# Votes of a digit search: a VectorE reduction over turned 32x32 blocks in place of a TensorE matmul

### What is the reference?

```python
def _moe2_ref(x, w_gate, w1, w2):          # x 3072x512, 8 experts
    cap = N // E
    logits = x @ w_gate
    order = np.argsort(-logits.flatten())
    for idx in order:
        tok, e = int(idx) // E, int(idx) % E
        if assigned[tok] >= 0 or counts[e] >= cap:
            continue
        assigned[tok] = e
        counts[e] += 1
    for e in range(E):
        mask = assigned == e
        out[mask] = np.maximum(x[mask] @ w1[e], 0.0) @ w2[e]
    return out

# reference: x = attention(q, k, v); x = s * relu(x @ w_in)**2 + b, times w_out; _moe2_ref(x)
```

### Which lines change?

The vote matmul is gone, with its weights `unit16`, its memsets on GpSimd, its PSUM slice and the two semaphores of the way there and back. VectorE writes its tests into `full`, 32 partitions high (a 63-way digit in two parts side by side), and one `tensor_reduce` with `apply_transpose=True`, which reads each test value 32 times over, sums over the partitions and leaves each expert's digit on all 32 partitions. Four operations then write the digit times its unit, added to the digits before, into the four bands of 32 partitions of `votes`. The list of the round before, which TensorE made behind the sixth vote, now stands between the sixth count's wait and its first matmul.

```diff
--- before.py
+++ after.py
@@ -84,20 +84,20 @@
 WAY_AT = [sum(WAYS[:k]) for k in range(PASSES + 1)]
 HIGH_BITS, LOW_BITS = -65536, 65535
 
+BAND = 32
 PLACES = 32
 GROUPS = CAP // PLACES
 PACK = P // PLACES
 
 
 ROUND_AT, ROUND = 11, 50
-COUNT_AT, VOTE_AT = [0, 6, 13, 20, 26, 32], [3, 9, 16, 23, 28, 34]
+COUNT_AT = [0, 6, 13, 20, 26, 32]
 RANK_AT = 38
 ROUTE = {}
 for _r in range(EXPERTS - 1):
     _at = ROUND_AT + _r * ROUND
     for _k in range(PASSES):
         ROUTE[_at + COUNT_AT[_k]] = ("count", _r, _k)
-        ROUTE[_at + VOTE_AT[_k]] = ("vote", _r, _k)
     ROUTE[_at + RANK_AT] = ("rank", _r, 0)
 ROUTE[_at + RANK_AT + 6] = ("rank", EXPERTS - 1, 0)
 ROUTE[_at + RANK_AT + 13] = ("list", EXPERTS - 2, 0)
@@ -220,7 +220,6 @@
         put = region(C + 16 * KB, 16 * KB)
         x2 = put("x2", [P, OUT_STAGE, DM])
         late_hot = put("late_hot", [P, P])
-        unit16 = put("unit16", [P, PASSES, P], BF16)
         masked, same = put("masked", [P, TILES, EXPERTS]), put("same", [P, TILES, EXPERTS])
         chosen16, owner16 = put("chosen16", [P, TILES, EXPERTS], BF16), put("owner16", [P, TILES, EXPERTS], BF16)
         top, choice = put("top", [P, TILES]), put("choice", [P, TILES])
@@ -228,7 +227,8 @@
         key = put("key", [P, TILES])
         floor, ceiling = put("floor", [P, 1]), put("ceiling", [P, 1])
         alive, picked = put("alive", [P, EXPERTS]), put("picked", [P, 1])
-        short, full16 = put("short", [P, EXPERTS]), put("full16", [P, EXPERTS], BF16)
+        short, full = put("short", [P, EXPERTS]), put("full", [BAND, 3 * EXPERTS])
+        digit, votes = put("digit", [BAND, 2 * EXPERTS]), [put(f"votes{i}", [P, EXPERTS]) for i in range(2)]
         room, left, owned = put("room", [P, EXPERTS]), put("left", [P, EXPERTS]), put("owned", [P, EXPERTS])
         expert_cap, closing = put("expert_cap", [P, EXPERTS]), put("closing", [P, EXPERTS])
         token_cap, owner, fresh = put("token_cap", [P, TILES]), put("owner", [P, TILES]), put("fresh", [P, TILES])
@@ -275,7 +275,6 @@
         count_ps, owned_ps = bank[4][:, 0:P // 32 * EXPERTS], bank[5][:, 0:TILES * EXPERTS]
         list_ps = bank[4][:, 300:300 + PACK * 2 * GROUPS]
         rank_ps, total_ps = bank[5][:, 0:2 * TILES], bank[5][:, 2 * TILES:4 * TILES]
-        vote_ps = bank[5][:, 200:200 + EXPERTS]
         ways_ps = bank[5][:, 256:256 + WAY_AT[PASSES]]
         turn_ps = bank[3:6]
 
@@ -326,7 +325,7 @@
         table_done, att_decay_made, q_decay_made = sem("table_done"), sem("att_decay_made"), sem("q_decay_made")
         turned_in = [sem(f"turned_in{c}") for c in range(QUADS)]
         zeroed, ones_filled = sem("zeroed"), sem("ones_filled")
-        consts_cast, units_filled = sem("consts_cast"), sem("units_filled")
+        consts_cast = sem("consts_cast")
         piece_in = [sem(f"piece_in{i}") for i in range(STAGE)]
         piece_hi, piece_lo = sem("piece_hi"), sem("piece_lo")
         att_in = {n_: [sem(f"{n_}_in{i}") for i in range(4)] for n_ in ("qT", "kT", "kin", "vin")}
@@ -347,7 +346,7 @@
         down_done, rows_done, x2_copied = sem("down_done"), sem("rows_done"), sem("x2_copied")
         x2_stored = [sem(f"x2_stored{i}") for i in range(OUT_STAGE)]
         route_op = sem("route_op")
-        over_ready, count_done, full_ready, vote_done = sem("over_ready"), sem("count_done"), sem("full_ready"), sem("vote_done")
+        over_ready, count_done = sem("over_ready"), sem("count_done")
         member_ready, rank_done, where_ready, list_done = sem("member_ready"), sem("rank_done"), sem("where_ready"), sem("list_done")
         owner_ready, owned_done = sem("owner_ready"), sem("owned_done")
         list_ready, expert_ready = sem("list_ready"), sem("expert_ready")
@@ -673,10 +672,6 @@
 
             pool.wait_ge(up_done, STEPS)
             pool.memset(x2[:, LATE % OUT_STAGE, :], 0.0).then_inc(zeroed, 1)
-            pool.memset(unit16[:, :, :], 0.0).then_inc(units_filled, 1)
-            pool.wait_ge(units_filled, 1)
-            for k_ in range(PASSES):
-                pool.memset(unit16[0:WAYS[k_], k_, :], UNIT[k_]).then_inc(units_filled, 1)
 
             def gather(p):
                 pool.wait_ge(list_ready, p + 1)
@@ -1113,6 +1108,8 @@
                 for t in range(0, TILES, n_):
                     if t % (TILES // 2) == 0:
                         pe.wait_ge(over_ready, 2 * (r * PASSES + k_) + 1 + 2 * t // TILES)
+                    if r and k_ == PASSES - 1 and t == 0:
+                        list_tokens(r - 1)
                     last = pe.matmul(count_ps[:, 0:n_ * EXPERTS], over16[:, t * (P // n_):(t + n_) * (P // n_)],
                                      chosen16[:, t:t + n_, :].rearrange("p t e -> p (t e)"),
                                      start=(t == 0), stop=(t == TILES - n_))
@@ -1120,14 +1117,6 @@
                 if r and k_ == 0:
                     count_owned(r - 1)
 
-            def vote(r, k_):
-                pe.wait_ge(full_ready, r * PASSES + k_ + 1)
-                pe.wait_ge(units_filled, PASSES + 1)
-                pe.matmul(vote_ps, unit16[:, k_, :], full16[:, :], start=(k_ % HIGH == 0), stop=True,
-                          skip_group_check=True).then_inc(vote_done, 1)
-                if r and k_ == PASSES - 1:
-                    list_tokens(r - 1)
-
             def rank(r):
                 pe.wait_ge(member_ready, r + 1)
                 m = member16[:, :, :].rearrange("p a t -> p (a t)")
@@ -1151,8 +1140,6 @@
             def route(what, r, k_):
                 if what == "count":
                     count(r, k_)
-                elif what == "vote":
-                    vote(r, k_)
                 elif what == "rank":
                     rank(r)
                 else:
@@ -1430,7 +1417,7 @@
             dve.wait_ge(g_lo_done, STEPS)
             dve.wait_ge(quad_done, QUADS * N_BLK)
             dve.memset(over16[:, :], 0.0)
-            dve.memset(full16[:, :], 0.0)
+            dve.memset(full[:, :], 0.0)
             dve.memset(expert_cap[:, :], BIG)
             dve.memset(owner[:, :], 0.0)
             dve.memset(room[:, :], float(CAP))
@@ -1485,20 +1472,39 @@
                     link(dve.tensor_tensor(short[to:to + w, :], missing[at:at + w, :],
                                            count_ps[at:at + w, a * EXPERTS:(a + 1) * EXPERTS], ALU.subtract))
                     missing = short
-                dve.tensor_tensor(full16[0:w, :], count_ps[0:w, 0:EXPERTS], short[0:w, :], ALU.is_ge).then_inc(full_ready, 1)
+                parts, first = (2, EXPERTS) if w > BAND else (1, 0)
+                for part_ in range(parts):
+                    n_rows = min(w - part_ * BAND, BAND)
+                    rows = slice(part_ * BAND, part_ * BAND + n_rows)
+                    at = first + part_ * EXPERTS
+                    last = dve.tensor_tensor(full[0:n_rows, at:at + EXPERTS], count_ps[rows, 0:EXPERTS], short[rows, :], ALU.is_ge)
+                link(last)
+                wide = parts * EXPERTS
+                link(dve.tensor_reduce(digit[:, 0:wide], full[:, first:first + wide].unsqueeze(2).to_broadcast([BAND, wide, BAND]),
+                                       AX.X, ALU.add, apply_transpose=True))
+                if parts == 2:
+                    link(dve.tensor_tensor(digit[:, 0:EXPERTS], digit[:, 0:EXPERTS], digit[:, EXPERTS:wide], ALU.add))
 
             def voted(r, k_):
-                dve.wait_ge(vote_done, r * PASSES + k_ + 1)
-                link(dve.tensor_reduce(floor[:, :], vote_ps, AX.X, ALU.max))
+                vote, before = votes[k_ % 2], votes[(k_ + 1) % 2]
+                for band in range(P // BAND):
+                    rows = slice(band * BAND, (band + 1) * BAND)
+                    if k_ % HIGH == 0:
+                        last = dve.tensor_scalar(vote[rows, :], digit[:, 0:EXPERTS], UNIT[k_], None, ALU.mult)
+                    else:
+                        last = dve.scalar_tensor_tensor(vote[rows, :], digit[:, 0:EXPERTS], UNIT[k_], before[0:BAND, :],
+                                                        ALU.mult, ALU.add)
+                link(last)
+                link(dve.tensor_reduce(floor[:, :], vote[:, :], AX.X, ALU.max))
                 if k_ + 1 == HIGH:
                     link(dve.tensor_scalar(ceiling[:, :], floor[:, :], LEAST, None, ALU.add))
                     link(dve.scalar_tensor_tensor(key[:, :], high[:, :], ceiling[:, 0:1], low[:, :], ALU.subtract, ALU.add))
                     over(HIGH, key)
-                    link(dve.scalar_tensor_tensor(alive[:, :], vote_ps, floor[:, 0:1], prio, ALU.is_equal, ALU.mult))
+                    link(dve.scalar_tensor_tensor(alive[:, :], vote[:, :], floor[:, 0:1], prio, ALU.is_equal, ALU.mult))
                 elif k_ + 1 < PASSES:
                     over(k_ + 1, high if k_ + 1 < HIGH else key, floor)
                 else:
-                    link(dve.scalar_tensor_tensor(alive[:, :], vote_ps, floor[:, 0:1], alive[:, :], ALU.is_equal, ALU.mult))
```

(1 more changed line is left out.)

### What does the profiler show before the change?

One profiled execution on the slowest core, in us unless ns is written; L12 is line 12 of the kernel. 1 busy time (PEld: TensorE's weight loads), 2 busy tenths in 40 slices (PEclk: granted clock), 3 DMA queues, 4 the chain that ended last, 5 costly groups with the idle time before them and its releaser, 6 DMA issues.

```text
span 926.3 us, 18516 instructions
## 1 busy us (share of the span) xinstructions
PE 919.4 (99%) x7449; PEld 749.2 (81%) x7449; DVE 516.3 (56%) x1218; ACT 295.9 (32%) x557; POOL 225.4 (24%) x216
## 2 busy tenths in 40 slices
PE   8999999999999999999999999999999999999998
PEld 6777877777877777777777777778998998998997
DVE  6775666555655466467676765773534434434420
ACT  3543344434444352010101010101443534534521
POOL 5232322222221000001110111001443553553621
PEclk9999999999999999999999999999999999999999
DMA  9986666656764478667676767284635635635500
GB/s 334 334 312 238 252 244 218 239 210 236 262 229 182 182 250 326 241 208 226 215 237 195 241 208 229 82 267 152 232 117 180 204 119 178 204 121 175 182 35 34
DMA packets 81317, 192.93 MB, mean 208 GB/s; under 512 B 8880, under 2 KB 17584, under 8 KB 81232
## 3 DMA queue, kind: packets, MB, share of 16 engines
q1 hardware_dynamic: 77200, 178.98, 57.0%
q0 software_dynamic: 3840, 12.59, 4.1%
q10 hardware_dynamic: 192, 0.19, 0.1%
HBM read 128.54 MB, written 63.18 MB: 207 GB/s over the span
## 4 chain that ended last, share of the span: by engine, by line
PE 99%; DVE 1%; issue 0%; POOLq 0%; POOL 0%; ACT 0%; DVEq 0%
PE bank L1203 29%; PE bank L1086 29%; PE bank L1247 14%; PE bank L1262 14%; PE bank L1011 2%; PE bank L921 1%; PE bank L879 1%; PE bank L909 1%; PE bank L1223 1%; PE bank L945 1%; PE bank L1116 1%; PE bank L884 0%; PE bank L970 0%; PE bank L981 0%; PE bank L1035 0%
## 5 line engine op out<-in xcount | busy, mean ns | idle before, releaser
L1086 PE MATMUL bank<-x,wi_hi 128*128 128x512 f32 x768 | 240.0, 394 | 0.0
L1086 PEld LDWEIGHTS bank<-x,wi_hi 128*128 128x128 f32 x768 | 141.9, 188 | 36.8 <-ACT u_sb L745 5.9
L700 POOL TENSOR_TENSOR w_lo<-w_raw,w_hi 128x512 fp32r<-128x512 f32 x72 | 93.4, 1306 | 299.9 <-ACT w_hi L818 299.8
L1086 PE MATMUL bank<-x,wi_lo 128*128 128x512 f32 x384 | 149.4, 390 | 0.0
L1333 DVE SCALAR_TENSOR_TENSOR u_sb<-u_sb,cst 128x512 f32<-128x512 f32 x96 | 80.5, 838 | 102.6 <-ACT u_sb L745 102.6
L1203 PE MATMUL bank<-wo_b,g_back 128*128 128x512 f32 x552 | 136.9, 398 | 0.0
L818 ACT ACTIVATE w_hi<-w_raw 128x512 fp32r<-128x512 f32 x128 | 76.6, 636 | 155.0 <-DMA w_raw<-in_w 154.5
L1203 PEld LDWEIGHTS bank<-wo_b,g_back 128*128 128x128 f32 x552 | 100.0, 188 | 19.2 <-issue 0.8
L745 ACT ACTIVATE u_sb<-bank 128x512 f32<-128x512 f32 x96 | 57.4, 598 | 180.7 <-PE bank L1086 144.0
L1640 DVE TENSOR_TENSOR w_lo<-w_raw,w_hi 128x512 fp32r<-128x512 f32 x56 | 60.1, 1073 | 63.1 <-ACT w_hi L818 62.6
L1635 DVE SCALAR_TENSOR_TENSOR e_lo<-bank,e_hi 128x384 fp32r<-128x384 f32 x64 | 35.4, 554 | 100.4 <-ACT e_hi L856 100.4
(11 more groups left out here) (209 smaller groups left out, 1210.5 us busy)
## 6 DMA issues: line engine op xcount, KB each, us to landing
g_rows<-g_sb SPq DMA_DIRECT2D x96, 512.0 KB, 3.1
g_back<-g_rows SPq DMA_DIRECT2D x80, 512.0 KB, 4.0
w_raw<-in_w SPq DMA_DIRECT2D x128, 256.0 KB, 3.7
x_rows<-x SPq DMA_DIRECT2D x25, 256.0 KB, 4.7
g_back<-g_rows SPq DMA_DIRECT2D x16, 384.0 KB, 4.6
kT<-in_k_turned SPq DMA_DIRECT2D x22, 256.0 KB, 4.4
qT<-in_q_turned SPq DMA_DIRECT2D x22, 256.0 KB, 4.7
vin<-in_v SPq DMA_DIRECT2D x22, 256.0 KB, 3.8
```

Of the source, the lines that this page charges most:

```text
L700: pool.tensor_tensor(low, w_raw[:, (p * E_PIECES + n) % RAW, :], high.bitcast(F32), ALU.subtract).then_inc(w1_lo_done, 1)
L1086: last = pe.matmul(up[i % 2][:, :], w[:, t, fs], x[:, half, t, :], start=(n_ == 0), stop=(n_ == len(products) - 1))
```

### What were the times without the change?

| | |
|---|---|
| time, median of 3 | 928.77 us |
| span of the profiled execution | 926.3 us |
| TensorE matmuls busy | 919.4 us (99%) |
| TensorE weight loads busy | 749.2 us (81%) |
| VectorE busy | 516.3 us (56%) |
| ScalarE busy | 295.9 us (32%) |
| chain that ended last | PE 99%, DVE 1% |
| granted TensorE clock | 9 tenths or more of full speed in all 40 slices |
| first and last vote of the trace | 368.9 us, 615.6 us |

### Did it help?

Run time stayed within half a per cent, up by 0.38%.

The changed kernel takes 931.94 us, the median of 6 runs (931.22 to 933.83), against 928.78 us for the kernel before on the same chip (928.05 to 929.39): a ratio of 1.0038 with a 95% interval of 1.0027 to 1.0048. It is 3.2 us slower. I had forecast 923.5 us, range 919 to 929. The profiled execution of the changed kernel is the slowest of its six (933.83 us), so a sum of delays read from its trace is somewhat more than the median's.

What follows compares the result with a forecast made beforehand. The prediction took TensorE, busy for 99% of the span, to bound the kernel: 928.8 - 11.0 for the removed votes + 5.5 for new stalls, about 923.3 us. It predicted 923.5 us, range 919 to 929.

Steps and rivals of the forecast that it cites:

- mostly fills idle time: VectorE's added work, about 52 us, was to fall largely into the 49.0 us it stood waiting for votes.
- little later on average: VectorE's answers to TensorE were to come only slightly later despite about 52 us of added work.
- The addition: VectorE's new work per count: 1.0 us for a 31-way digit, 1.7 us for a 63-way one, about 52 us.
- The gain: Removing 42 vote matmuls from TensorE's queue, 0.26 us of weight-queue stand each, was to save about 11 us.
- The stalls: New TensorE waits at two places of a round without slack, in six rounds each, 5 to 6 us in all.
- the first count of a round: Input done at about 440.35 against a count at 440.71; 0.5 to 0.7 us of new stall, in six rounds.
- the count behind `where`: VectorE begins there only 1.3 us after TensorE's count has begun; 0.3 us of new stall, in six rounds.
- The other side: Transposed reduction costs 1 us or more, every count waits 0.3 to 0.5 us, about 933 us; chance of slower 0.09.

### Why was the prediction wrong?

I had forecast 923.5 us, as 11 us won by taking 42 votes off TensorE and 5.5 us lost to new stalls; measured were 931.94 us, against 928.78 us before. The step that failed was that VectorE's added 52 us "mostly fills idle time", with answers "little later on average": what disturbs VectorE stood at nothing in the sum, and cost 8.0 us. The addition was right: with GpSimd's subtractions cut to one column in both kernels VectorE is busy for 52.5 us more between the first count and the last numbering of tokens (163.7 and 216.2 us), although with the gaps between its operations a 31-way digit takes some 1.2 us from test to `floor` and a 63-way one 1.8 us, where I had put 1.0 and 1.7. That it fills idle time was right as well. But the idle time was not spare. It took up what GpSimd does to VectorE, and I had not asked what else came out of it.

**The main cause.** During the routing (seven rounds, each of which closes one expert after six counts and votes) GpSimd makes 16 subtractions of 128x512, 1.29 us each, for the first expert's weights. A VectorE operation with both inputs in SBUF, and some with one, that comes up during one stands still until it ends: an operation of 0.36 us took 1.46 us, one of 0.22 us took 1.22 us. In the changed kernel 13 of the 16 held VectorE so, 11.2 us in all, and about 8 us reached the kernel's time. With the subtractions cut to one column the changed kernel took 923.98 us in place of 931.94; the kernel before, so cut, took 928.69 us, as always. In the kernel before, VectorE sat 49.0 us waiting for votes and 19.6 us waiting for counts, so a hold of 1 us was absorbed by the next wait. With the votes made by VectorE only 10.7 us of waits for counts are left, and a hold goes on to TensorE's next count.

**More of VectorE's work can be held than before.** This is the smaller part of the same cause. The votes came out of PSUM before; now the band writes read `digit` and the earlier `votes` from SBUF, and `alive` reads `votes` and a constant from SBUF. Four holds fell on band writes. With `digit` in PSUM they were gone, but the kernel took 931.09 us, only 0.85 us less, and 9 holds of 7.9 us on other operations remained.

The Trainium skill, "SBUF — State Buffer", section "Who interferes with whom", says of this that a VectorE instruction with two SBUF inputs contends with a GpSimd instruction that reads SBUF, not with one that only writes, that `tensor_scalar` can take the shared pair too, and that `tensor_reduce` never does on this chip. The runs agree on each, with fills of zeros, which only write, set in the subtractions' place (926.13 us): `top` with two inputs took 1.21 us under a subtraction and 0.18 us under a fill, a one-input `folded` took 0.42 us in place of 0.18 under a fill, and the transposed reduction took its 0.43 us with a subtraction over it.

**The gain was over-sized.** I took the 0.26 us for which the weight queue stands at a vote as the price of its wait, 11 us in all. A vote's removal shortened the distance between two counts by 0.15 us, an estimated 6.3 us for 42. In the kernel before, 42 extra waits alone cost nothing (928.49 us) and made the weight queue stand nowhere; a second matmul right behind each vote cost 0.5 us for 42 (928.97 us); and the same matmul by itself between large ones, without a wait, some 0.14 us each, with the weight queue standing 0.27 us ahead of it. So the stand comes with the turn to a small matmul and not with the wait, and only about half of it reaches the time.

**The stalls were put in the right places for the wrong reason.** I had named the first count of a round and the count behind `where` (the fourth, whose results VectorE takes only after part of the list of the round before), with 5 to 6 us from VectorE's longer chain. With GpSimd's subtractions cut to one column there is hardly a stall at either: from a round's numbering of its tokens to the next first count it is 8.32 us, as before; within the first count some 0.1 us is lost, in four rounds; and from the fourth count to the next it is 4.33 us, which is the 4.49 us of before less a vote. With the subtractions whole the first count is the place most often late, by 0.8 us in four of six rounds. I forecast a sum of -11 and +5.5 us. It was -6.3 us for the votes; a remainder of +1.6 us, which makes up the 4.7 us between the two kernels with cut subtractions (923.98 and 928.69 us), and of which the trace shows 0.8 us at the last numbering (4.99 us behind the one before, and not 4.23), 0.5 us at the last round's sixth count and 0.5 us at the first counts; and +8.0 us for the holds. That gives +3.3 us, where 3.2 us was measured; the sum closes because its terms are differences of these same runs, and is no test by itself. The list's new place is within the remainder: alone, in the kernel before, it cost 1.2 us (929.6 us).

**The other side.** I had named the transposed reduction at two or three times a plain one as the way to a slower kernel. It costs 432 ns for 256 elements and 700 ns for 512, about as a plain one would (353 ns for 192). The kernel ended slower by another way.

The trace before did show it: a one-input operation of 24 elements in the preparation of a round took 1.15 us where its mean was 317 ns over seven, with GpSimd's subtraction over it.

```profile
438.11 1.41 POOL L700 TENSOR_TENSOR w_lo<-w_raw,w_hi 128x512 fp32r<-128x512 f32 x1 [10.20 <-ACT w_hi L818]
438.41 1.15 DVE L1469 TENSOR_SCALAR folded<-top 128x24 int32<-128x24 int32 x1
```

It stood in the preparation whose slack I had priced at a first count, and I did not ask for its cause.

With each subtraction set to begin under a comparison that reads from PSUM, the changed kernel takes 924.1 us, 0.9954 of the kernel before. That this lies beside the 923.5 us that I had forecast for the change alone is luck: the gain at the votes and the loss to stalls were both put too high. The same places in the kernel before gave 928.09 us, so both parts are needed.

### What carries over to other kernels?

Idle time of an engine off the critical path may be what absorbs its disturbances: before filling it, look for single operations of that engine that take several times their usual time, and find what runs over them. Where VectorE is on the chain, GpSimd's work that reads SBUF belongs under VectorE operations that take an input from PSUM, or under reductions, which were never held; a wait on a semaphore is enough to put it there. And what a small matmul costs among large ones is read from the distance between the steps around it, not from the time for which the weight queue stands.

### What did the runs show of the hardware?

- A hold lasts until GpSimd's instruction ends, however short VectorE's own operation is: 8 elements took 1.22 us in place of 0.22. Two comparisons that read one input from PSUM took 1.92 us with and without GpSimd. A hold shows in the profile as a long operation, not as a wait.
- GpSimd is held as well, when a VectorE operation with two SBUF inputs is running already: in the kernel before, subtractions that began 0.27 and 0.31 us ahead of such an operation's end took 1.41 and 1.46 us in place of 1.29 us; one that began 0.35 us ahead of the end of a comparison with an input in PSUM took its 1.29 us.
- A fill by GpSimd (0.53 us) holds most one-input SBUF operations of VectorE, but not two-input ones; a subtraction (1.29 us) holds both. `folded` took 0.42 us under a fill and 1.15 us under a subtraction, in place of 0.18 us.
- A reduction over turned 32x32 blocks costs about as much as a plain one by its number of elements: 432 ns for 256 and 700 ns for 512, against 353 ns for 192. Neither kind was held in any trace.
- A small matmul between large ones costs TensorE about 0.14 us in the places tried, though the weight queue stands 0.26 to 0.28 us ahead of it; a second right behind it costs 0.01 us (0.5 us for 42), and a wait already met nothing that can be measured (0.1 us for 42).
- With the subtractions doubled in the changed kernel, the granted clock fell to 0.50 for 3.4 us behind two of the longest stands of the weight queue (1.89 and 2.24 us), and not behind a third of 1.99 us.
